# Decay masks of a fused attention and mixture-of-experts kernel, made on chip instead of through DRAM

**Profiler page.** One profiled execution on the slowest core, in us unless ns is written; L12 is line 12 of the kernel. 1 busy time (PEld: TensorE's weight loads), 2 busy tenths in 40 slices (PEclk: granted clock), 3 DMA queues, 4 the chain that ended last, 5 costly groups with the idle time before them and its releaser, 6 DMA issues.

```text
span 674.8 us, 11447 instructions
## 1 busy us (share of the span) xinstructions
PE 598.3 (89%) x4033; PEld 549.0 (81%) x4033; DVE 354.6 (53%) x670; ACT 261.3 (39%) x423; POOL 192.1 (28%) x220
## 2 busy tenths in 40 slices
PE   2699747999999999975469999999999999999993
PEld 2588527889888988843359999999999999999992
DVE  3588571576667666733823255453635536263511
ACT  2244601355445544538013334343433434343320
POOL 2000011211221221020054227254362735443252
PEclk9999957999999999978579999999999999999998
DMA  6967831796776677574041537455583745642111
GB/s 196 353 231 258 271 149 57 240 327 213 240 242 207 213 240 225 178 268 155 1 104 48 176 110 212 129 168 165 146 251 113 207 127 161 171 146 71 49 50 49
DMA packets 40667, 116.72 MB, mean 173 GB/s; under 512 B 10403, under 2 KB 11427, under 8 KB 39069
## 3 DMA queue, kind: packets, MB, share of 16 engines
q1 hardware_dynamic: 27222, 89.51, 41.5%
q0 software_dynamic: 11264, 26.25, 13.0%
q10 hardware_dynamic: 2154, 0.60, 0.4%
HBM read 100.78 MB, written 17.12 MB: 175 GB/s over the span
## 4 chain that ended last, share of the span: by engine, by line
PE 84%; DMA 5%; DVE 5%; ACT 2%; issue 2%; POOL 0%; SPq 0%; POOLq 0%; DVEq 0%; ACTq 0%
PE bank L834 12%; PE bank L835 12%; PE bank L836 12%; PE bank L873 7%; PE bank L874 7%; PE bank L875 7%; PE bank L855 4%; PE bank L854 4%; PE bank L853 4%; PE bank L810 3%; PE bank L710 2%; PE bank L820 2%; PE bank L703 2%; PE bank L690 2%; DMA mask<-pow_d 1%
## 5 line engine op out<-in xcount | busy, mean ns | idle before, releaser
L834 PE MATMUL bank<-xTh,W 128*128 128x224 f32 (+1 forms) x512 | 164.4, 321 | 2.5 <-DVE xTl L1165 2.5
L835 PE MATMUL bank<-xTl,W 128*128 128x224 f32 (+1 forms) x512 | 161.7, 316 | 0.0
L836 PE MATMUL bank<-xTh,W 128*128 128x224 f32 (+1 forms) x512 | 161.7, 316 | 0.0
L1171 DVE SCALAR_TENSOR_TENSOR hTl<-bank,hTh 128x224 fp32r<-128x224 f32 (+1 forms) x128 | 62.8, 491 | 138.1 <-ACT hTh L561 137.4
L561 ACT ACTIVATE hTh<-bank 128x224 fp32r<-128x224 f32 (+1 forms) x128 | 56.1, 438 | 165.8 <-PE bank L836 164.8
L834 PEld LDWEIGHTS bank<-xTh,W 128*128 128x128 f32 x512 | 99.1, 194 | 3.7 <-DVE xTl L1165 3.0
L835 PEld LDWEIGHTS bank<-xTl,W 128*128 128x128 f32 x512 | 99.2, 194 | 0.6
L836 PEld LDWEIGHTS bank<-xTh,W 128*128 128x128 f32 x512 | 98.9, 193 | 0.2
L873 PE MATMUL bank<-hTh,W 128*128 128x416 f32 x256 | 92.1, 360 | 0.0
L874 PE MATMUL bank<-hTl,W 128*128 128x416 f32 x256 | 89.8, 351 | 0.0
L875 PE MATMUL bank<-hTh,W 128*128 128x416 f32 x256 | 89.7, 350 | 0.0
(11 more groups left out here) (165 smaller groups left out, 829.4 us busy)
## 6 DMA issues: line engine op xcount, KB each, us to landing
raw<-moe_w_dram SPq DMA_DIRECT2D x64, 512.0 KB, 6.3
x_all<-moe_w_dram SPq DMA_DIRECT2D x64, 512.0 KB, 4.4
qkv<-att_in_dram SPq DMA_DIRECT2D x12, 1024.0 KB, 6.8
x_d<-x_all SPq DMA_DIRECT2D x12, 256.0 KB, 7.5
out_dram<-zeros SPq DMA_DIRECT2D x1, 3072.0 KB, 13.5
x_all<-x_d SPq DMA_DIRECT2D x12, 256.0 KB, 6.1
xrow<-x_d,picked_ids POOLq DMA_INDIRECT x36, 5.8
gate_row<-gates_d,picked_gate POOLq DMA_INDIRECT x32, 3.7
```

The costliest lines, as they stand in the source:

```text
L834: pe.matmul(h, w1_at(0, k, j), xTh[:, k, 0:n], start=(k == 0), stop=False)
L835: pe.matmul(h, w1_at(0, k, j), xTl[:, k, 0:n], start=False, stop=False)
L836: last = pe.matmul(h, w1_at(1, k, j), xTh[:, k, 0:n], start=False, stop=(k == KD - 1))
L1171: nc.vector.scalar_tensor_tensor(out=hTl[:, j, 0:NC[s]], in0=h_ps[j % 3][:, 0:NC[s]], scalar=0.0, in1=hTh[:, j, 0:NC[s]], op0=ALU.max, op1 ...
```

**Starting point.**

- time, median of 3 runs: 673.66 us (668.58 to 674.22)
- the profiled execution: time, span: 676.59 us, 674.8 us
- TensorE busy: 598.3 us (89%)
- VectorE busy: 354.6 us (53%)
- ScalarE busy: 261.3 us (39%)
- GpSimd busy: 192.1 us (28%)
- chain that ended last, by engine: PE 84%, DMA 5%, DVE 5%, ACT 2%, issue 2%
- mean granted TensorE clock: 0.95 of full

**Computes.**

```python
Dmask = np.where(rel >= 0, lam[:, None, None] ** rel[None, :, :], 0.0)   # rel = i - j
lam_pow = lam[:, None, None] ** (pos[None, :, None] + 1)
...
intra = np.einsum('bhic,bhjc->bhij', qb, kb) * Dmask[None]
intra = np.einsum('bhij,bhjd->bhid', intra, vb)
inter = np.einsum('bhid,bhde->bhie', qb * lam_pow[None], kv_state)
out[:, :, sl] = intra + inter
kb_dec = kb * rev_pow[None]                     # lam ** (block - 1 - pos)
kv_state = lam_block[None, :, None, None] * kv_state + np.einsum('bhsd,bhse->bhde', kb_dec, vb)
...
x = _moe_ref(x=x, **moe_kwargs)                 # top-1 routing, relu(x w1) w2, gated
return _moe2_ref(x=x, **moe2_kwargs)            # top-2 routing with noise
```

**Modification.** VectorE no longer makes the powers. GpSimd makes `ident` first, copies `lam` and doubles the powers in seven multiplies (`powers`, exponents 1 to 128). VectorE clears the mask and reduces `ident` to `stair`, a 32-wide identity repeated in each group of 32 partitions; from it, five rounds of multiply and add (shift by n, times `lam ** n`) make `near`, the 32-wide triangle of powers. ScalarE copies `near` to the four diagonal blocks of the mask, and VectorE makes what lies right of each of the first three from the powers times the block's last column. The tile loads 1 to 3 are issued at once, the DRAM tensor is gone, and VectorE's part of the embedding's norm comes behind the first two tiles' masked scores.

```diff
@@ -42,9 +42,7 @@
     PC = WN // 4
     HERE = 4
     TOPK = (1, 2)
-    ROW = 2 * P + 1
-    SHIFTS = 4
-    COPIES = P // SHIFTS + SHIFTS - 1
+    Q = 32
     NC = [TT * P * k // E + 32 for k in TOPK]
     RT = [2, 4]
     TR = [NC[s] // RT[s] for s in range(2)]
@@ -148,7 +145,10 @@
         lgA = sb("lgA", [2 * 32, TT // 2, P], at=att)
         xT = [sb(f"xT{b}", [P, KD, P], at=att) for b in range(2)]
         qkv = [sb(f"qkv{i}", [P, 4, D], at=att) for i in range(4)]
-        powz = sb("powz", [P, H, ROW], at=att)
+        powers = sb("powers", [P, H, P + 1], at=att)
+        near = sb("near", [P, H, Q], at=att)
+        near_add = sb("near_add", [P, H, Q], at=att)
+        stair = sb("stair", [P, Q], at=att)
         emb_s = sb("emb_s", [E, 2, D], at=att)
         emb_n = sb("emb_n", [E, 4], at=att)
         qs = [sb(f"qs{b}", [P, HP, P], at=att) for b in range(2)]
@@ -209,12 +210,6 @@
         def split4(ap):
             return ap.rearrange("p (k t) -> p k t", k=4)
 
-        def load_mask(eng, b):
-
-            eng.dma_start(mask[b::SHIFTS, :, :],
-                          bass.AP(tensor=pow_d.tensor, offset=b * (H * ROW - 1) + P,
-                                  ap=[[H * ROW - SHIFTS, P // SHIFTS], [ROW, H], [1, P]])).then_inc(mask_in, 16)
-
         def piece(c):
 
             part = slice(c % 4 * PC, (c % 4 + 1) * PC)
@@ -272,12 +267,7 @@
 
             load_qkv(0, 0)
             sp.dma_start(emb_s[:, 0, :], emb).then_inc(emb_in, 16)
-            sp.wait_ge(pow_made, 1)
-            load_qkv(1, 1)
-            sp.wait_ge(pow_stored, 16)
-            for b in range(0, SHIFTS, 2):
-                load_mask(sp, b)
-            for j in range(2, 4):
+            for j in range(1, 4):
                 load_qkv(j, j)
             sp.dma_start(tau_c[:, 0:1], tau.partition_broadcast(P).rearrange("p a h -> p (a h)")).then_inc(misc_in, 16)
             sp.wait_ge(consts_made, 1)
@@ -349,8 +339,11 @@
 
         @block.gpsimd
         def _(pool):
+            nc.gpsimd.memset(ident[:, :], 0.0).then_inc(pool_step, 1)
             nc.gpsimd.memset(ones[:, :], 1.0).then_inc(pool_step, 1)
-            nc.gpsimd.memset(ident[:, :], 0.0).then_inc(pool_step, 1)
+            pool.wait_ge(pool_step, 2)
+            nc.gpsimd.affine_select(out=ident[:, :], in_=ident[:, :], compare_op=ALU.not_equal, fill=1.0, base=0,
+                                    pattern=[[-1, P]], channel_multiplier=1).then_inc(ident_made, 1)
             nc.gpsimd.memset(enT[:, :, :], 0.0)
             nc.gpsimd.memset(wg[:, :, :], 0.0)
             nc.gpsimd.iota(iota[:, :], pattern=[[1, P]], base=0, channel_multiplier=0,
@@ -359,14 +352,18 @@
                            allow_small_or_imprecise_dtypes=True)
             nc.gpsimd.iota(first_of[:, :], pattern=[[0, 2], [P, TT // 2], [P * TT // 2, 2]], base=0, channel_multiplier=0,
                            allow_small_or_imprecise_dtypes=True)
-            pool.wait_ge(pool_step, 2)
-            nc.gpsimd.affine_select(out=ident[:, :], in_=ident[:, :], compare_op=ALU.not_equal, fill=1.0, base=0,
-                                    pattern=[[-1, P]], channel_multiplier=1)
-
             nc.gpsimd.affine_select(out=upper[:, :], in_=ones[:, :], compare_op=ALU.is_gt, fill=0.0, base=0,
                                     pattern=[[1, P]], channel_multiplier=-1).then_inc(consts_made, 1)
             for b in range(2):
                 nc.gpsimd.memset(state[b][:, :, :], 0.0).then_inc(state_cleared, 1)
+            pool.wait_ge(lam_in, 16)
+            nc.gpsimd.tensor_copy(powers[:, :, 1:2], lam_b[:, :].unsqueeze(2)).then_inc(pow_step, 1)
+            n = 1
+            while n < P:
+                pool.wait_ge(pow_step, n.bit_length())
+                nc.gpsimd.tensor_tensor(out=powers[:, :, n + 1:2 * n + 1], in0=powers[:, :, 1:n + 1],
+                                        in1=powers[:, :, n:n + 1].to_broadcast([P, H, n]), op=ALU.mult).then_inc(pow_step, 1)
+                n *= 2
             nc.gpsimd.memset(zeros[:, :], 0.0).then_inc(zeros_made, 1)
             for s, k in enumerate(TOPK):
                 nc.gpsimd.memset(scan_on[s][:, :, 1:], 1.0)
@@ -500,18 +497,19 @@
 
         @block.scalar
         def _(act):
-            act.wait_ge(pow_made, 1)
-            act.dma_start(pow_d, powz[0:COPIES, :, :]).then_inc(pow_stored, 16)
-            for hh in range(2):
-                part = slice(hh * DH, (hh + 1) * DH)
-                nc.scalar.copy(qpow[part, :, :], powz[part, hh::2, P + 1:2 * P + 1]).then_inc(qpow_made, 1)
-            act.wait_ge(pow_stored, 16)
-            for b in range(1, SHIFTS, 2):
-                load_mask(act, b)
             act.wait_ge(emb_in, 16)
             nc.scalar.activation(emb_s[:, 1, :], emb_s[:, 0, :], ACT.Square, accum_out=emb_n[:, 0:1]).then_inc(emb_sq, 1)
             act.wait_ge(emb_sq, 1)
             nc.scalar.activation(emb_n[:, 1:2], emb_n[:, 0:1], ACT.Sqrt).then_inc(emb_root, 1)
+            act.wait_ge(mask_cleared, 1)
+            act.wait_ge(near_made, 1)
+            for i in range(P // Q):
+                part = slice(i * Q, (i + 1) * Q)
+                nc.scalar.copy(mask[part, :, part], near[part, :, :]).then_inc(near_kept, 1)
+            act.wait_ge(pow_step, P.bit_length())
+            for hh in range(2):
+                part = slice(hh * DH, (hh + 1) * DH)
+                nc.scalar.copy(qpow[part, :, :], powers[part, hh::2, 1:P + 1]).then_inc(qpow_made, 1)
             def take_emb():
 
                 act.wait_ge(consts_made, 1)
@@ -678,7 +676,7 @@
 
         @block.tensor
         def _(pe):
-            pe.wait_ge(consts_made, 1)
+            pe.wait_ge(ident_made, 1)
             def scores(t):
 
                 j, b = t % 4, t % 2
@@ -960,19 +958,27 @@
                 ins.then_inc(dve_step, 1)
                 dve.wait_ge(dve_step, steps[0])
 
-            nc.vector.memset(powz[:, :, 0:P], 0.0)
-            step(nc.vector.memset(powz[:, :, P:P + 1], 1.0))
-
-            dve.wait_ge(lam_in, 16)
-            step(nc.vector.tensor_copy(powz[:, :, P + 1:P + 2], lam_b[:, :].unsqueeze(2)))
+            nc.vector.memset(mask[:, :, :], 0.0).then_inc(mask_cleared, 1)
+            nc.vector.memset(near_add[:, :, :], 0.0)
+            dve.wait_ge(ident_made, 1)
+            step(nc.vector.tensor_reduce(stair[:, :], ident[:, :].rearrange("p (i u) -> p u i", u=Q), AX.X, ALU.add))
+            step(nc.vector.tensor_copy(near[:, :, :], stair[:, :].unsqueeze(1).to_broadcast([P, H, Q])))
             n = 1
-            while n < P:
-                ins = nc.vector.tensor_tensor(out=powz[:, :, P + n + 1:P + 2 * n + 1], in0=powz[:, :, P + 1:P + n + 1],
-                                              in1=powz[:, :, P + n:P + n + 1].to_broadcast([P, H, n]), op=ALU.mult)
+            while n < Q:
+                dve.wait_ge(pow_step, n.bit_length())
+                step(nc.vector.tensor_tensor(out=near_add[:, :, 0:Q - n], in0=near[:, :, 0:Q - n],
+                                             in1=powers[:, :, n:n + 1].to_broadcast([P, H, Q - n]), op=ALU.mult))
+                ins = nc.vector.tensor_tensor(out=near[:, :, n:Q], in0=near[:, :, n:Q], in1=near_add[:, :, 0:Q - n], op=ALU.add)
                 n *= 2
-                if n < P:
+                if n < Q:
                     step(ins)
-            ins.then_inc(pow_made, 1)
+            ins.then_inc(near_made, 1)
+            dve.wait_ge(near_made, 1)
+            dve.wait_ge(pow_step, P.bit_length())
+            for i in range(P // Q - 1):
+                part, n = slice(i * Q, (i + 1) * Q), P - (i + 1) * Q
+                nc.vector.tensor_tensor(out=mask[part, :, (i + 1) * Q:], in0=powers[part, :, 1:n + 1],
+                                        in1=near[part, :, Q - 1:Q].to_broadcast([Q, H, n]), op=ALU.mult).then_inc(mask_made, 1)
             nc.vector.memset(upd_ps[:, :], 0.0).then_inc(upd_cleared, 1)
 
             def scale_q(t):
@@ -1010,15 +1016,16 @@
                 dve.wait_ge(lg_done, m + 1)
                 nc.vector.tensor_copy(lgA[:, m, :], lg_ps[0:64, 0:P]).then_inc(lg_kept, 1)
 
+            dve.wait_ge(mask_made, P // Q - 1)
+            dve.wait_ge(near_kept, P // Q)
+            mask_scores(0)
+            decay_k(0)
+            mask_scores(1)
+            decay_k(1)
             dve.wait_ge(emb_root, 1)
             step(nc.vector.tensor_scalar(emb_n[:, 2:3], emb_n[:, 1:2], 1e-6, None, ALU.add))
             step(nc.vector.reciprocal(emb_n[:, 3:4], emb_n[:, 2:3]))
             nc.vector.tensor_scalar(emb_s[:, 1, :], emb_s[:, 0, :], emb_n[:, 3:4], None, ALU.mult).then_inc(emb_unit, 1)
-            dve.wait_ge(mask_in, 16 * SHIFTS)
-            mask_scores(0)
-            decay_k(0)
-            mask_scores(1)
-            decay_k(1)
             def rest_piece(s, g, c):
 
                 hi, lo = piece(c)
```

(6 more changed lines are left out.)

**Outcome.** Change in run time: -1.2%.

The kernel after takes 665.67 us (median of 4 runs, 664.14 to 666.82), the kernel before 673.94 us (median of 4, 668.58 to 674.85): 8.3 us less. The ratio is 0.9876, with a 95% interval of 0.9849 to 0.9903. Timed once more the ratio was 0.9912 (0.9879 to 0.9945): 665.28 against 671.79 us. The kernel after is faster in both, by between 0.5 and 1.5% by the outer ends of the two intervals.

A forecast was written before the change was run, and what follows sets the result against it. Until 22 us a serial chain of powers, store and mask loads was taken to decide the time, then TensorE almost to the end. 673.66 - 10 (earlier masked scores) + 0.6 (embedding) gave 664.0 us, range 660.0 to 669.0 us.

The forecast's parts named there:

- one serial chain: Kernel start: powers at 6.8 us, store 5.10 us, mask loads 9.36 us; without transfers, masked scores move from 22.06 to about 12 us.
- what the start gains should reach the end: After the first masked scores: TensorE sets the pace almost to the end, so the start's 10 us should stay.
- what the clock might cost over the whole kernel: TensorE, 598 us busy: a denser start costing 2% of its clock, 12 us, would give 676 us; slower by over 1%: 0.03.
- The embedding's 0.6 us: VectorE, embedding operations now behind the masks: they give back about 0.6 us of the gain.
- The mask's own sum: Mask making on chip: powers, near, products and copies leave the mask whole at about 11.5 us.
- the small triangle of powers: VectorE, the 32-wide triangle near: made at about 7.5 us.
- GpSimd's powers: GpSimd, eight power steps: start at about 3.5 us, take 4 us, powers at about 7.8 us.
- the products: VectorE, three products of 768, 512 and 256 values for the mask: some 2.2 us.
- VectorE's ten operations on the triangle: VectorE, ten operations of about 250 values on the 32-wide triangle: about 3.5 us, judged by its seven in 2.39 us.
- the gain of over 1%: Whole kernel: faster by over 1%, chance 0.79; within 1% had 0.18.
- The milder losses: Kernel start: slow GpSimd multiplies, or four one-megabyte loads delaying each other, only shrink the gain, to 668 us or so.

**Why the prediction was right, and where its terms were off.**

**The main cause.** The prediction said that until 22 us one serial chain decides, powers, a store to DRAM and mask loads, and that making the mask on chip would move the first masked scores from 22.06 to about 12 us. They moved to 11.93 us, by 10.1 us. That is the main cause of the measured gain: the trip through DRAM (5.10 us of store, 0.7 us of issue, 9.36 us of loads) is off the chain, and the work in its place costs less. It was separated from the other part of the change, the earlier tile loads: with the new mask and the loads held back to about their old times the kernel took 0.9915 (0.9885 to 0.9946) of the time of before, with the old mask and early loads 1.0018 (0.9988 to 1.0049).

**It reaches the end, less what the clock takes.** The prediction said that what the start gains should reach the end, since TensorE paces the rest. From the first matmuls with the state to the end the two traces of the kernel after have 639.0 and 640.4 us, the three of the kernel before 641.9, 638.5 and 638.8 us: a mean of 639.7 us on both sides. So in the profiled executions the later stages neither add nor take, and the gain is made at the start. There it was 10.1 us up to the state matmuls in one execution of the kernel after (22.85 against 32.95 us) and 7.0 us in another (25.99 us), in which the granted clock fell to half, 1.2 GHz, from about 14.4 to 24.7 us, after TensorE had been busy 0.73 of the 2.00 us before 14 us. What brings the fall is not shown: in the first of these executions TensorE was busy 0.72 us of the same 2.00 us, at the low clock still, and its clock came up later and stayed up to the state matmuls. With idle stretches of the first 13 us filled with 18 extra matmuls the state matmuls came at 22.85 us too, and the median time was the same (665.33 against 665.28 us). The prediction asked what the clock might cost over the whole kernel (2%, 12 us, which did not come: TensorE is busy 598.4 us, before 598.3 us) but put nothing for it in the first 30 us, where the earlier start moves matmuls. That missing term measured 3.1 us in one of two traces: 14.06 instead of 10.92 us from the masked scores to the state matmuls, with the same work. The Trainium skill, "TensorE: Matmul & The Clock Gate", Part 1, says that the number of slow matmuls at the start varies from run to run of the same kernel; the two traces agree: the first slow matmuls last to about 16 us in one, and in the other the first outputs at 13.27 us are fast already. The slow stretch from 14.4 us on comes after that start.

**The embedding's 0.6 us.** The sum added 0.6 us for the embedding's operations, now behind the first masks on VectorE. They take 0.75 us of busy time there, but from the masked scores to the state matmuls both kernels have the same stretch where the slow stretch is absent, 10.92 against 10.89 us. The term was nil: before, VectorE stood idle for 0.63 us ahead of its update of the state, waiting for TensorE's matmuls, and the embedding's operations now fill about that time (the update starts 4.31 us after the masked scores before, 4.36 us after).

**The mask's own sum.** It named 11.5 us for the whole mask, and the last product ended at 11.3 us, but in part by luck. The terms do not add up to 11.5 us: powers at 7.8 us and 2.2 us of products make 10.0 us, and nothing is said of the rest. That unexplained 1.5 us met an error of nearly the same size, the small triangle of powers from which the mask is built, which was put at 7.5 us and was ready at 9.17 us. GpSimd's powers were put at 7.8 us (a start at 3.5 us and 4 us of steps make 7.5 us) and ended at 7.9 us, the products took 2.1 us. VectorE's ten operations on the triangle were put at 3.5 us and took 5.2 us. 1.2 us of that comes from GpSimd's multiplies beside them: with the powers moved to VectorE they took 4.0 us. The chain had 0.48 us more in it that the sum did not have, VectorE's clearing of the memory that TensorE's update adds into, which ran beside the store before and cost nothing there.

**The time.** 664.0 us was predicted and 665.67 us measured, inside the range of 660.0 to 669.0 us; by the first timing the gain is 8.3 us against the forecast 9.7 us, by the second 6.5 us, with a ratio of 0.9912, just short of the gain of over 1% to which the prediction gave a chance of 0.79. The traces give 8.6 us (state matmuls at 33.0 us before, the mean of three, and 24.4 us after, the mean of two). The two timings differ in the kernel before and not in the kernel after: 673.94 and 671.79 us before, 665.67 and 665.28 us after. The kernel before has times in two groups, up to 672 us and from 673 us on; three of four fell in the upper group in the first timing, six of twelve in the second, and all three traces are of the upper one. The forecast started from 673.66 us, a time of the upper group; from 671.79 us the same sum would have given 662 us and missed by 3 us, so its closeness is luck in part. What makes the lower group quicker is not known, since no profile fell in it. So it is open, too, how much of the 10 us at the start the kernel gains over those executions: the old mask with early tile loads had its state matmuls 2.1 us earlier than the mean of the three traces and gained no time at all. The clock's 3.1 us in some executions is the one loss that a trace shows. The milder losses that the prediction named, slow GpSimd multiplies and tile loads that delay each other, did not come: GpSimd's eight steps took 4.3 us where about 4 us were put, and the second tile's scores ran at 9.26 us, before the mask was there.

**What to carry to other kernels.**

A small table that goes through DRAM on the way to the first useful work costs its transfers in full (here 5.10 us of store and 3.50 us of loads), and more when bulk loads run beside them (9.36 us of loads): make it on chip, or, if it has to be loaded, let nothing else be loaded until it is there (a single wait gave 0.4% here). When the start of a TensorE chain is moved forward, count the first microseconds at both clock levels: in one of two traces here the clock was at half for ten microseconds and cost 3.1 us. Do not read a gain of 1% from two profiles, since single stretches of unchanged work differed by 3 us from one execution to the next; and look at all times of the kernel before, as a median of a few can stand for one of two groups.

**What the runs showed of the hardware that was not expected.**

- Mask loads of 128 KB each, four of them, took 9.36, 9.54 and 8.31 us in three executions of the kernel before, with two tile loads of 1 MB issued behind them, and 3.50 us alone. The store of 281 KB took 5.10 us beside one tile load and 7.67 us beside three.
- GpSimd can hold VectorE up when both have their operands in SBUF, the core's working memory: a multiply of 128x192 values on VectorE took 1.08 us beside a GpSimd multiply and 0.36 us without. The Trainium skill, "SBUF — State Buffer", Who interferes with whom, says that a VectorE instruction with two SBUF inputs contends with a GpSimd instruction that reads SBUF, and these durations agree. A VectorE copy of 128x256 values took 2.23 us where GpSimd filled tiles until 4.5 us, and 1.37 us where its fills ended at 3.7 us; it ended within 0.2 us of the last fill in both. That the fills held it is inferred from these ends alone.
- Up to the first change that the profile recorded its clock column reads 1.00, though sixteen score matmuls at 6.85 us took 2.08 us and the same sixteen take 1.16 us later. At the start of a trace the durations tell the clock, not the column.
